# Attention weights turned in 32x32 blocks on VectorE and carried by transfers, in place of TensorE transposes

## The edit

The six transposes of a tile and the two copies go. In their place VectorE turns the tile in 32x32 blocks from `weights` into the new tile `turned`, five tiles behind the scores, and once a head 16 transfers on the sync engine's queue (four source groups of 32 partitions times four target groups, each of 32 x 6 runs of 192 float32 or 768 bytes, 144 KB) carry the blocks to their partitions in `pt`. The products with the values are made in two parts of three chunks, each part at one place of the head. The freed PSUM banks give a third score buffer. Cutting the keys moves from VectorE to GpSimd, rounding them from GpSimd to ScalarE (in two steps); the split of the last two pairs of x moves from GpSimd to ScalarE and VectorE. `ring_high` and `ring_low` now share memory with the attention part's tiles, so the first weight chunks are loaded during attention and cut once all scores are made. The diff, cut to its core:

```diff
@@ -68,7 +68,12 @@
     ALONE = 1e30
     PENALTY = float(2 ** 40)
     PAIR_ROW = pair_row(BITS)
-    LAG_NORM, LAG_T, LAG_PV, LAG_OUT = GROUP, TILES, 2 * TILES, 3 * TILES
+    LAG_NORM, LAG_T = GROUP, TILES - 1
+    QUAD = 4
+    ROWS = P // QUAD
+    RUN = TILES * ROWS
+    MOVES = 16 * QUAD * QUAD
+    BUFFERS = 3
     HASH = 3
     BIT_ROWS = 64
...
@@ -116,7 +119,8 @@
     first = [
         ("weights", [P, TILES, S], F32),
-        *[(f"pt{i}", [P, TILES, S], F32) for i in range(2)],
+        *[(f"turned{i}", [P, TILES, QUAD, RUN], F32) for i in range(2)],
+        *[(f"pt{i}", [P, TILES, QUAD, RUN], F32) for i in range(2)],
         *[(f"q_main{i}", [P, S], F32R) for i in range(2)],
         *[(f"q_mask{i}", [P, S], F32R) for i in range(2)],
...
@@ -265,14 +270,26 @@
             sp.dma_start(q_mask[n][PAIR_ROW:PAIR_ROW + 2 * BITS, :].bitcast(F32),
                          k_mask[n][QUERY_ROW:QUERY_ROW + 2 * BITS, :].bitcast(F32)).then_inc(bits_moved[n], 16)
-        def prepare(h, n, values):
+        def move_weights(h, n):
+
+            sp.wait_ge(transposed, TILES * h + TILES)
+            for of in range(QUAD):
+                for to in range(QUAD):
+                    sp.dma_start(pt[n][to * ROWS:(to + 1) * ROWS, :, of, :],
+                                 turned[n][of * ROWS:(of + 1) * ROWS, :, to, :]).then_inc(moved[n], 16)
+
+        def prepare(h, n, weights_of, again, values):
             sp.wait_ge(q_low, h - 1)
             sp.wait_ge(k_low, h - 1)
             load_queries(h, n)
+            if again:
+                sp.wait_ge(attended, h - 4)
             load_keys(h, n)
             move_high(h - 1, 1 - n)
             move_bits(h - 1, 1 - n)
+            if weights_of:
+                move_weights(h - 3, 1 - n)
             if values:
                 sp.wait_ge(attended, h - 3)
...
@@ -285,18 +302,25 @@
         load_values(0, 0)
         load_values(1, 1)
         for n in two:
-            prepare(2 + n, n, False)
-        with sp.Fori(2, PAIRS) as pair:
+            prepare(2 + n, n, n == 1, False, False)
+        for n in two:
+            prepare(4 + n, n, True, n == 1, True)
+        with sp.Fori(3, PAIRS) as pair:
             for n in two:
-                prepare(2 * pair + n, n, True)
+                prepare(2 * pair + n, n, True, True, True)
         move_high(HEADS - 1, 1)
         move_bits(HEADS - 1, 1)
         for n in two:
+            sp.dma_start(ring_raw[n][:, 0:UP_COLS], w_up[n]).then_inc(ring_loaded[n], 16)
+        for n in two:
+            sp.wait_ge(attended, HEADS - 4 + n)
+            move_weights(HEADS - 3 + n, 1 - n)
...
@@ -387,12 +417,12 @@
                 n, i = s // TILES, s % TILES
                 h = 2 * pair + n
                 more = not (last and n == 1)
-                if i == 0 and more:
-                    round_keys(pair + n, h + 1, 1 - n, begun == 0 and n == 0)
-                if i == 1 and more:
-                    cut_queries(h + 1, 1 - n)
                 if begun or s >= LAG_NORM:
                     normalise(pair, s, not begun and s == LAG_NORM)
+                if i == 0 and more:
+                    cut_queries(h + 1, 1 - n)
+                if i == 1 and more:
+                    cut_keys(h + 1, 1 - n, SLOTS * pair + (s - LAG_NORM + 1) if begun or n else None)
                 if begun >= 2:
                     split_out(pair, s)
...
             act.wait_ge(q_loaded[n], 16 * pair + 16)
             high_of(q_main[n][:, :], q_raw[n][:, :]).then_inc(q_high, 1)
-        def bring_first(pair, s, begun):
-
-            u = s - LAG_T
-            head, at = u // TILES, slice((u % TILES) * P, (u % TILES + 1) * P)
-            act.wait_ge(transposed, 2 * SLOTS * pair + (2 * u + 1))
-            if u % TILES == 0 and begun + head >= 2:
-                act.wait_ge(attended, 2 * pair + (head - 1))
-            nc.scalar.activation(pt[head % 2][:, 0:GROUP, at],
-                                 transpose_bank(0).rearrange("p (c q) -> p c q", q=P),
-                                 ACT.Copy).then_inc(copied_first, 1)
-
-        def exponentials(pair, s, bringing):
+        def round_keys(pair, h, n):
+            act.wait_ge(k_loaded[n], 16 * pair + 16)
+            nc.scalar.activation(k_raw[n][:, :], k_raw[n][:, :], ACT.Copy, scale=SCALE).then_inc(k_scaled, 1)
+            act.wait_ge(k_scaled, h)
+            high_of(k_main[n][:, :], k_raw[n][:, :]).then_inc(k_high, 1)
+
+        def exponentials(pair, s, again):
             i = s % TILES
             act.wait_ge(max_ready, SLOTS * pair + (s + 1))
-            if bringing:
-                act.wait_ge(transposed, 2 * SLOTS * pair + (2 * (s - LAG_T) + 2))
+            if again:
+                act.wait_ge(transposed, SLOTS * pair + (s - TILES + 1))
+            at = i % BUFFERS
             nc.scalar.activation(weights[:, i, :].rearrange("p (j k) -> p j k", j=2),
-                                 bank[:, 2 * (i % 2):2 * (i % 2) + 2, 0:HALF], ACT.Exp,
+                                 bank[:, 2 * at:2 * at + 2, 0:HALF], ACT.Exp,
                                  bias=minus_max[:, s:s + 1],
                                  accum_out=row_sum[:, s:s + 1]).then_inc(exp_done, 1)
-        def evict(pair, s, begun):
-
-            head, j = s // TILES - LAG_OUT // TILES, s % TILES
+        def evict(pair, head, j, begun):
+
             own, held_in = (slice(m * D, m * D + D) for m in (head % 2, j))
             if j == 0:
                 act.wait_ge(attended, 2 * pair + (head + 1))
                 if begun >= 2 or head + 2 * begun >= 2:
                     act.wait_ge(x_low_ready, pair + (1 if head % 2 == 0 else 0))
-            nc.scalar.activation(x_sum[own, j * HALF:(j + 1) * HALF], bank[held_in, 6 + head % 2, 0:HALF],
+            nc.scalar.activation(x_sum[own, :].rearrange("p (i g c) -> p g i c", g=QUAD, c=ROWS)[:, 2 * j:2 * j + 2],
+                                 bank[held_in, 6 + head % 2, 0:HALF].rearrange("p (g i c) -> p g i c", g=2, c=ROWS),
                                  ACT.Copy).then_inc(evicted, 1)
         def slots(pair, begun, last):
             for s in range(SLOTS):
                 n, i = s // TILES, s % TILES
-                bringing = begun or s >= LAG_T
-                if bringing:
-                    bring_first(pair, s, 2 * begun)
-                exponentials(pair, s, bringing)
+                exponentials(pair, s, begun or s >= TILES)
+                if i == TILES - 1 and not last:
+                    round_queries(pair + 1, n)
                 if i == 0 and not (last and n == 1):
-                    round_queries(pair + n, 1 - n)
-                if i < 2 and SLOTS * begun + s >= LAG_OUT:
-                    evict(pair, s, begun)
+                    round_keys(pair + n, 2 * pair + n + 1, 1 - n)
+                if i in (1, 2) and 2 * begun + n >= 3:
+                    evict(pair, n - 3, i - 1, begun)
         act.wait_ge(warm_ready, 1)
...
@@ -625,15 +643,15 @@
                 nc.vector.tensor_scalar(k_mask[n][0:CONST_ROW, j * HALF:(j + 1) * HALF], bank[rows, 6 + n, 0:HALF],
                                         0.0, bit_scale[rows, :], ALU.is_gt, ALU.mult).then_inc(bits_parts, 1)
-        def bring_second(pair, s, begun):
+        def turn(pair, s, begun):
             u = s - LAG_T
-            head, at = u // TILES, slice((u % TILES) * P, (u % TILES + 1) * P)
-            dve.wait_ge(transposed, 2 * SLOTS * pair + (2 * u + 2))
-            if u % TILES == 0 and begun + head >= 2:
-                dve.wait_ge(attended, 2 * pair + (head - 1))
-            nc.vector.tensor_copy(pt[head % 2][:, GROUP:TILES, at],
-                                  transpose_bank(1).rearrange("p (c q) -> p c q", q=P)).then_inc(copied_second, 1)
+            n, i = (u // TILES) % 2, u % TILES
+            dve.wait_ge(normalised, SLOTS * pair + (u + 1))
+            if i == 0 and begun:
+                dve.wait_ge(moved[n], MOVES * pair)
+            nc.vector.transpose(turned[n][:, :, :, i * ROWS:(i + 1) * ROWS].rearrange("p c g q -> p (c g) q"),
+                                weights[:, i, :].rearrange("p (b k) -> p b k", k=ROWS)).then_inc(transposed, 1)
         def statistics(pair, s):
...
@@ -766,47 +786,33 @@
                 last = mm(side_bank(n), proj_under[:, at], k_mask[n][:, cols], start=False, stop=j == 1)
             last.then_inc(bits_summed, 1)
-        def transpose_half(pair, s, j, first):
-
-            u = s - LAG_T
-            if j == 0:
-                pe.wait_ge(normalised, SLOTS * pair + (u + 1))
-            if not first:
-                pe.wait_ge((copied_first, copied_second)[j], SLOTS * pair + u)
-            for c in range(GROUP):
-                k = GROUP * j + c
-                done = nc.tensor.transpose(transpose_bank(j)[:, c * P:(c + 1) * P],
-                                           weights[:, u % TILES, k * P:(k + 1) * P], identity[:, :])
-            done.then_inc(transposed, 1)
-
-        def attend(pair, s):
-
```

(120 more changed lines are left out.)

29 lines of the change are left out of this document (5 added, 24 removed).

## What the kernel has to compute

```python
q_bucket, k_bucket = bits of (q @ proj > 0), bits of (k @ proj > 0)      # 6 bits each
scores = where(q_bucket == k_bucket, q @ k.T / sqrt(64), -1e9)
attn = exp(scores - max(scores))
attn = attn / (sum(attn) + 1e-9)
x = (attn @ v), heads side by side                                      # 1536 x 512
h = max(x @ w1, x @ w2, x @ w3)                                         # 512 -> 768
y = h @ w_out                                                           # 768 -> 512
t = y @ w_in                                                            # 512 -> 2048
g = where(t >= 1, t, where(t <= -1, 0, (t + 1) ** 2 / 4))
out = g @ w_out2                                                        # 2048 -> 512
```

## Baseline

| | before |
|---|---|
| median of 3 runs | 765.5 us (763.78 to 766.11) |
| profiled execution | 767.23 us, its span 765.4 us |
| TensorE busy | 734.2 us (96%) |
| VectorE busy | 440.4 us (58%) |
| GpSimd busy | 397.9 us (52%) |
| ScalarE busy | 307.0 us (40%) |
| granted TensorE clock, mean | 0.982 of full speed |

### Its profile

The page is one execution under the profiler, slowest core; times in us unless marked ns, Lnnn a source line. Parts: engine busy times, 40 slices in busy tenths (PEclk is TensorE's granted clock), DMA queues, the critical chain, the costliest instruction groups (busy, mean ns, idle before and its releaser), DMA issues.

```text
span 765.4 us, 12422 instructions
## 1 busy us (share of the span) xinstructions
PE 734.2 (96%) x3988; PEld 629.6 (82%) x3988; DVE 440.4 (58%) x688; ACT 307.0 (40%) x602; POOL 397.9 (52%) x463
## 2 busy tenths in 40 slices
PE   6899999999999959999999999998999999999997
PEld 5766676667666549999988999887999998989996
DVE  6878888888888504443145555563444225555554
ACT  3566666676666501111133334332111124334333
POOL 4655867667767462432465454461434256454441
PEclk8999999999999979999999999999999999999999
DMA  4213222332221211111222112214111112221112
GB/s 154 65 56 104 88 64 66 83 106 64 66 70 27 93 49 75 41 41 35 76 64 75 55 55 75 89 51 156 41 62 27 47 56 82 69 68 55 56 40 82
DMA packets 22458, 52.17 MB, mean 68 GB/s; under 512 B 2740, under 2 KB 4916, under 8 KB 22440
## 3 DMA queue, kind: packets, MB, share of 16 engines
q1 hardware_dynamic: 20712, 48.80, 20.7%
q10 hardware_dynamic: 1728, 3.15, 1.1%
HBM read 45.29 MB, written 3.15 MB: 63 GB/s over the span
## 4 chain that ended last, share of the span: by engine, by line
PE 76%; DVE 11%; ACT 7%; issue 4%; POOL 1%; DMA 1%; DVEq 0%; POOLq 0%; SPq 0%; ACTq 0%
PE bank L850 15%; PE bank L851 15%; PE bank L852 15%; PE bank L791 10%; PE bank L778 8%; PE bank L806 6%; DVE work_c L734 6%; PE bank L809 4%; DVE work_a L731 3%; ACT work_a L554 2%; ACT g_high L460 2%; ACT work_b L552 1%; PE bank L763 1%; PE bank L766 1%; PE bank L764 1%
## 5 line engine op out<-in xcount | busy, mean ns | idle before, releaser
L329 POOL TENSOR_TENSOR gate_cell<-identity 1x1 f32<-1x1 f32 x139 | 26.8, 193 | 337.2 <-PE bank L852 251.2
L734 DVE TENSOR_TENSOR work_c<-work_a,work_b 128x384 f32<-128x384 f32 x64 | 82.5, 1290 | 73.8 <-ACT work_a L554 73.8
L658 DVE TENSOR_REDUCE minus_max<-bank 128x1 f32<-128x768 f32 x96 | 91.8, 957 | 35.6 <-PE bank L809 33.3
L850 PE MATMUL bank<-x_high,ring_high 128*128 x288 | 97.6, 339 | 9.3 <-POOL ring_low L423 9.3
L483 ACT ACTIVATE weights<-bank,minus_max 128x768 f32<-128x768 f32 x96 | 86.5, 901 | 44.4 <-DVE minus_max L658 44.0
L369 POOL TENSOR_SCALAR weights<-weights,row_inv,row_uniform 128x768 f32<-128x768 f32 x96 | 104.1, 1089 | 0.0
L423 POOL TENSOR_TENSOR ring_low<-ring_raw,ring_high 128x512 fp32r<-128x512 f32 (+2 forms) x52 | 98.9, 1901 | 4.3
L852 PE MATMUL bank<-x_high,ring_low 128*128 x288 | 97.3, 338 | 0.0
L851 PE MATMUL bank<-x_low,ring_high 128*128 x288 | 97.3, 338 | 0.0
L850 PE MATMUL bank<-y_high,ring_high 128*128 128x384 f32 x256 | 86.9, 339 | 2.0 <-ACT work_b L552 2.0
L852 PE MATMUL bank<-y_high,ring_low 128*128 128x384 f32 x256 | 86.7, 339 | 0.0
(11 more groups left out here) (107 smaller groups left out, 1401.8 us busy)
## 6 DMA issues: line engine op xcount, KB each, us to landing
ring_raw<-w_up SPq DMA_DIRECT2D x12, 768.0 KB, 4.5
ring_raw<-w_in SPq DMA_DIRECT2D x32, 256.0 KB, 2.7
out_raw<-w_out SPq DMA_DIRECT2D x32, 256.0 KB, 2.6
q_raw<-q_t SPq DMA_DIRECT2D x16, 384.0 KB, 3.4
k_raw<-k_t SPq DMA_DIRECT2D x16, 384.0 KB, 4.0
v_raw<-v_r SPq DMA_DIRECT2D x16, 192.0 KB, 2.4
ring_raw<-w_mid SPq DMA_DIRECT2D x8, 384.0 KB, 3.0
out<-staged ACTq DMA_DIRECT2D x12, 256.0 KB, 2.5
```

The lines of the kernel that those rows point to most:

```text
L658: nc.vector.tensor_reduce(minus_max[:, s:s + 1], bank[:, 2 * (i % 2):2 * (i % 2) + 2, 0:HALF], AX.XY, ALU.max, negate=True).then_inc(max_r ...
L734: nc.vector.tensor_tensor(work_c[:, j, :], work_a[:, j, :], work_b[:, j, :], ALU.add).then_inc(g_ready, 1)
L850: mm(out, w_pair[0], x_pair[0], start=start, stop=False)
```

## Forecast, written ahead of the run

The prediction took VectorE to bound attention at about 2.35 us a tile instead of TensorE's 2.57, saving 21 us over 96 tiles. With the rest even, 765.5 - 21 gave 745 us; it forecast 747 us, range 727 to 780.

## On the chip

Change in run time: +5.4%.

| | before | after |
|---|---|---|
| median, same chip | 765.8 us (763.78 to 766.36) | 806.2 us (802.81 to 807.27) |
| ratio of after to before, 95% interval | | 1.0535 (1.0494 to 1.0577) |
| span of the profiled execution | 765.4 us | 801.0 us |
| one head of attention | 15.57 us | 17.63 us |
| first feed-forward matmul | 280.39 us | 322.24 us |

The 35.6 us by which the span grew fall on four stretches. Up to the last such start: 238.74 us before, 266.49 after, 27.7 us more. From there to the start of the last row maximum: 17.3 and 27.5 us, 10.2 more. From there to the first feed-forward matmul: 24.3 and 28.2, 3.9 more. The feed-forward part: 485.0 and 478.8, 6.2 less.

A forecast was written before the change was run, and what follows sets the result against it.

The forecast's parts named there:

- TensorE would be relieved: Attention: the six transposes of a tile leave TensorE, 0.84 us a tile, taking it from 2.57 to about 1.7 us.
- VectorE would become the bound, at 2.35 us a tile, 14.1 us a head: Attention: VectorE's work of 2.2 us a tile, 2.35 with gaps, replaces TensorE's 2.57 as the bound.
- 0.9 us was estimated: VectorE's turn of 128x768 values in attention, estimated from a reduction over as many elements that takes 0.96 us.
- with small gaps: Attention: VectorE's 2.2 us of work a tile was taken to become about 2.35 us of elapsed time.
- A piece of 768 bytes was priced at 50 ns, 9.6 us a head, "just inside 14 us" with 4 us of loads: Transfers of turned weights in attention: 49,152 pieces at 50 ns each, expected to fit within a head beside the loads.
- The 123 ns for 2.2 KB: DMA before the change: average packet time and size over 6,207 packets, cited when pricing the 768 byte pieces.
- The end of attention would be even: The last turned head's travel, about 8 us, was to be offset by about 8 us of GpSimd work now overlapped.
- The feed-forward part would not change: The part after attention was expected to take the same time as before, adding nothing to the sum.
- The way to a slower kernel that was named, 16.5 us a head and 785 us: Attention: pieces cost 75 ns or more, or GpSimd's traffic stretches the turn; chance of a slower kernel overall 0.27.

## Looking back

### Why the prediction was wrong

The main cause of the outcome: with the transposes gone, a head of attention is held by two things that both lie near 17 us, above the 15.57 us at which TensorE held it before. One is a circle of waits through TensorE, VectorE and GpSimd (or ScalarE), 17.1 us round. The other is the carrying of the turned weights: 16 transfers a head that the sync engine issues in a row in 11.9 us, ahead of the small transfer that the next scores wait for, through DMA engines that are 94% busy. The number that shows the two is the pair of experiments: with half of the transfers of turned weights left out the kernel took 786.0 us, with the order of three pieces of work changed (TensorE's first block of products with the values, GpSimd's cuts, ScalarE's evictions) 803.2 us, with both 748.4 us, against 806.2 us for the change as it is and 765.8 us before.

- *TensorE would be relieved.* Right. It went from busy all the time between 60 and 130 us to 71%.
- *VectorE would become the bound, at 2.35 us a tile, 14.1 us a head.* The sum was nearly right, but VectorE did not become the bound: in the changed kernel it was 77% busy. The turn took 963 ns where 0.9 us was estimated, and it kept that length beside GpSimd. Only in the kernel with both ceilings lowered was VectorE 98% busy, with 14.90 us a head. That this kernel's 748.4 us lie beside the 747 us that were predicted is luck: it leaves out half of the transfers, at the end of attention too.
- *The step that failed: the highest sum of busy times was taken as the time of a head, "with small gaps".* Each engine runs its instructions in program order, and the change put new work where others wait: a block of twelve matmuls with the values (2.2 us) on TensorE between tiles 4 and 5, in place of four at each tile; the keys' cut (1.8 us) on GpSimd behind the normalising; the evictions one tile later. In the kernel with half of the transfers the chain of waits closes on itself after 17.09 us with no engine full. That a circle of about this length was also in the kernel before, hidden behind TensorE's own work, is argued, not shown. That the three changes of order open it shows in the time only together with half of the transfers (786.0 to 748.4 us); how much each of the three weighs was not separated. Moving the block alone, with the weights carried in pieces of 4,608 bytes, gave 0.6 us a head.
- *The issuing of the transfers was put at nothing.* The prediction counted what 256 more transfers cost the DMA engines and not what they cost the sync engine, nor what is queued behind them. Sixteen in a row took it 11.9 us a head. With the order of the three pieces of work changed, the chain of waits goes through this row of issues, the loads behind it and the small transfer of the bucket bits, and comes round in 35.5 us for two heads, 17.7 us a head.
- *A piece of 768 bytes was priced at 50 ns, 9.6 us a head, "just inside 14 us" with 4 us of loads.* The term was mis-sized: a piece took 64 ns, which is 12.3 us, and all traffic 16.6 us of 16 engines a head. At these packet times that alone is above the 15.57 us of before and would have forbidden a gain. The 123 ns for 2.2 KB that the estimate leaned on were mostly loads from device memory, and moves from partition to partition ran at half their rate (medians).
- *The end of attention would be even.* It was not: from the last bucket bits to the first feed-forward matmul the kernel after took 14.1 us more (55.8 against 41.7). TensorE waited 9.96 us in one piece for the moved weights of a head near the end and 9.26 us ahead of the products of the last head, whose 16 transfers took 11.8 us to issue.
- *The feed-forward part would not change.* It gave back 6.2 us. Before, its first 6 us ran at a granted clock of 0.50; after, they ran at 1.00, which is worth about 3 us (an estimate from the two clocks). That its first weight chunks were cut already is the likely rest, not shown by a run.
- *The way to a slower kernel that was named, 16.5 us a head and 785 us.* It named the transfers, with 75 ns as condition. The condition did not come true, yet a head took 17.63 us and the kernel 806.2 us, as both circles were missing from it.

What stays open: how much of the second ceiling is the sync engine's order and how much the bytes. Leaving out half of the transfers halves both. With 768 byte pieces and the order changed the 16 engines were 95.5% busy, so the bytes alone would allow a head of about 16.9 us where 17.73 was measured. With 4,608 byte pieces and the order changed they had only 0.87 x 16.97 = 14.8 us of work a head, and a head still took 2 us longer than with half of the transfers, so there the bytes are not what holds it. With ScalarE issuing the two small transfers the kernel took 807.4 us, but the first circle was still closed then; no run did this with the order changed, nor spread the sixteen transfers over two issuing engines.

### What to carry to other kernels

When the bottleneck engine of a software pipeline is relieved, compare not only the other engines' sums, the one that issues the transfers among them, but also the longest circle of waits through their program orders: follow the chain of waits back until it comes to the same instruction of the round before, and leave out what was waiting only for the relieved engine. Blocks of work that an engine does in one piece, in the middle of such a circle, belong in it with their full length. An engine that issues transfers also works in order: a small transfer that the next round needs should not stand behind sixteen that it does not need. Price a transfer from rows of the same kind: here, moves within SBUF cost twice what loads did per byte (medians). When removing one suspect changes little, remove the two strongest at once before a third is blamed.

### What was not expected of the hardware

Transfers between groups of 32 partitions ran at about half the rate of loads. Per DMA engine, 768 bytes in 64 ns are 12.0 GB/s and 4,608 bytes in 335 ns are 13.8, against 3,072 bytes in 121 ns (median), 25 GB/s, for the packets of this size, most of which come from device memory into all 128 partitions. The kernel before already had such a row: of its transfers of the queries' high part, within partitions 64 to 127, the last 32 packets of 3,072 bytes that began within 2.6 us of the issue took 246 ns (median), 12.5 GB/s. The size of the pieces mattered little, which the runs with 1,536 and 4,608 bytes show (799.9 and 793.9 us). A cause for the half rate was not isolated. The Trainium skill, SBUF — State Buffer, section "Door 1: The DMA port swizzle (why `[64,N]` ≈ `[32,N]`)", says that the rate depends on how many of 16 ports the partitions reach and that partitions 0 to 31 reach 8 of them, with an asymptote near 218 GB/s. The traces agree: over 16 engines the three rates are 192, 220 and 200 GB/s, and the loads' 406; no run here moved the same bytes with both halves of the partitions in one transfer. The Trainium skill, DMA: Bandwidth & Descriptors, section "Specifications", puts the smallest transfer for full rate at 512 bytes. The trace agrees in so far as pieces of 768 bytes lost only 13% against pieces of 4,608.

Issuing was not cheap beside the transfers. One move of 144 KB took the sync engine 0.59 to 1.32 us to issue (median 0.70, with 768 byte pieces and the order changed), and 3.6 us (median) passed from issue to landing; with pieces of 4,608 bytes, a sixth of their number, the median was still 0.59 us.

The turn in 32x32 blocks of 128x768 float32 values took 963 ns on VectorE and kept that length beside a GpSimd that was 66% busy (946 to 980 ns between 60 and 250 us).
